# Attention in 64-row chunks: TensorE's straight-line code becomes a loop of six trips, the gate products move behind it, and each pass ends with the next chunk's scores

## The edit

TensorE's 36 chunks become a loop of six trips with six chunks written out in each. The waits inside compare with register values that are worked out from the trip number (three values for each chunk). Every chunk now has a cross and a state product, also where the state is zero or isn't needed. The order of the chunks goes by gate groups of six, and batches take turns, so VectorE saves and restores the running state of the batch that is left. The rings of QKV have six slots. The five gate groups are multiplied behind the loop, each is copied once by ScalarE, and 15 selection products with a 0/1 table add the four partial results and transpose them; VectorE copies the result once. In a chunk the order is now state, keys, cross, out, scores of the next chunk, in place of state, keys, scores, cross, out. VectorE pads the gate weights before its first mask.

```diff
+CHUNKS = B * NC
+TRIPS = CHUNKS // RING
+SPLIT = W // C
+ORDER = ([(0, c) for c in range(SPLIT)] + [(1, c) for c in range(SPLIT)] +
+         [(0, c) for c in range(SPLIT, NC)] + [(2, c) for c in range(2 * SPLIT - NC)] +
+         [(1, c) for c in range(SPLIT, NC)] + [(3, c) for c in range(2 * SPLIT - NC)] +
+         [(2, c) for c in range(2 * SPLIT - NC, NC)] + [(3, c) for c in range(2 * SPLIT - NC, NC)])
+assert len(ORDER) == CHUNKS and SPLIT == RING
...
-        GATES = ((0, 0, 5), (0, 1, 14), (1, 0, 20), (2, 0, 26), (1, 1, 29), (2, 1, 35))
+        GATES = [(g // 2, g % 2, SPLIT * g + SPLIT - 1) for g in range(NG)]
+        GBANK, LOGITS = (1, 7, 6, 2, 3), 4
...
+            def load_chunk(n):
+                if n >= RING:
+                    sp.wait_ge(s_stp, n - RING + 1)
+                sp.dma_start(QKV[n % RING][:, :, :, :], qkv[ORDER[n][0], ORDER[n][1]]).then_inc(s_qkv[n % RING], 16)
...
-                if n in (19, 21, 23, 25):
-                    first_x_term((19, 21, 23, 25).index(n))
+            for n in range(CHUNKS):
+                decay_q(n)
+                decay_v(n)
+                if n in (18, 20, 22, 24):
+                    first_x_term((18, 20, 22, 24).index(n))
+            nc.gpsimd.memset(cp[:, 0:1], 0.0).then_inc(s_qT, 2)
+            nc.gpsimd.memset(cp[:, 1:2], 0.0).then_inc(s_vd, 1)
...
-            def gate_copy(g, part):
-
-                at = bank[GB[g]]
-                if part == 0:
-                    act.wait_ge(s_gate, g + 1)
-                    if g > 0:
-                        act.wait_ge(s_gsum, 2 * g)
-                    nc.scalar.activation(GS[:, :], at[2 * SQ:P, 0:W], ACT.Copy).then_inc(s_gcopy, 1)
-                else:
-                    act.wait_ge(s_gsum, 2 * g + 1)
-                    nc.scalar.activation(GS[0:SQ, :], at[SQ:2 * SQ, 0:W], ACT.Copy).then_inc(s_gcopy, 1)
+            def gate_copy(g):
+
+                act.wait_ge(s_gate, g + 1)
+                nc.scalar.activation(GS[g][:, :], bank[GBANK[g]][:, 0:W], ACT.Copy).then_inc(s_gcopy, 1)
...
+            for g in range(NG - 1):
+                gate_copy(g)
...
+                (b, c), (b1, c1) = ORDER[n], ORDER[n + 1]
+                old, new = ST[n % 3], ST[(n + 1) % 3]
+                dve.wait_ge(s_st, n + 1)
+                if b1 == b:
+                    dve.wait_ge(s_sk, n + 2)
+                    nc.vector.tensor_tensor(new[:, :, :, :], old[:, :, :, :], SK[n % 3][:, :, 0:2, :],
+                                            ALU.add).then_inc(s_st, 1)
+                    return
+                if c1 > 0:
+                    ins = nc.vector.tensor_copy(new[:, :, :, :], SV[b1 % 2][:, :, :, :])
                 else:
-                    dve.wait_ge(s_st, states(n))
-                    ins = nc.vector.tensor_tensor(ST[(c + 1) % 3][:, :, :, :], ST[c % 3][:, :, :, :],
-                                                  SK[n % 3][:, :, 0:2, :], ALU.add)
+                    ins = nc.vector.memset(new[:, :, :, :], 0.0)
+                if c < NC - 1:
+                    link(ins)
+                    dve.wait_ge(s_sk, n + 2)
+                    ins = nc.vector.tensor_tensor(SV[b % 2][:, :, :, :], old[:, :, :, :], SK[n % 3][:, :, 0:2, :],
+                                                  ALU.add)
                 ins.then_inc(s_st, 1)
...
-            def gate_sum(g, part):
-
-                rows, at = (2 - part) * SQ, bank[GB[g]]
-                dve.wait_ge(s_gcopy, 2 * g + part + 1)
-                nc.vector.tensor_tensor(at[0:rows, 0:W], at[0:rows, 0:W], GS[0:rows, :], ALU.add).then_inc(s_gsum, 1)
...
+            def gate_tokens():
+
+                dve.wait_ge(s_sel, 1)
+                nc.vector.tensor_copy(LX[:, 0:(NG - 1) * TPB, 0:E],
+                                      bank[LOGITS][:, 0:(NG - 1) * TPB * E].rearrange("p (t e) -> p t e", e=E)
+                                      ).then_inc(s_lgt, 1)
...
+            dve.wait_ge(s_wgz, 1)
+            dve.wait_ge(s_wg1, 16)
+            nc.vector.tensor_copy(wgp[:, :, 0:E], wgraw[:, :, :]).then_inc(s_wgh, 1)
             mask(0)
             state(0)
-            for n in range(B * NC):
-                if n < B * NC - 1:
+            for n in range(CHUNKS):
+                if n < CHUNKS - 1:
                     mask(n + 1)
-                if n + 1 < B * NC and (n + 1) % NC < NC - 1:
+                if n + 1 < CHUNKS - 1:
...
-                if n == 4:
-                    dve.wait_ge(s_wgz, 1)
-                    dve.wait_ge(s_wg1, 16)
-                    nc.vector.tensor_copy(wgp[:, :, 0:E], wgraw[:, :, :]).then_inc(s_wgh, 1)
-                for g in range(NG - 1):
-                    if n in (GATES[g][2] + 3, GATES[g][2] + 4):
-                        gate_sum(g, n - GATES[g][2] - 3)
-                    if n in (GATES[g][2] + 5, GATES[g][2] + 6):
-                        k0 = 2 * (n - GATES[g][2] - 5)
-                        gate_tokens(g, range(k0, k0 + 2))
...
+            w1_sums_lo(0)
+            gate_tokens()
...
-            def chunk(n):
-                c = n % NC
-                if n + 1 < B * NC and (n + 1) % NC < NC - 1:
-                    state(n + 1)
-                if n + 3 < B * NC:
-                    keys(n + 3)
-                if n + 1 < B * NC:
-                    scores(n + 1)
+            def gate(g):
+
+                sb, half, n = GATES[g]
+                for a in range(ND):
+                    last = mm(bank[GBANK[g]][SQ * a:SQ * a + SQ, 0:W], wgp[:, a, :], Xf[sb][:, a, half, :],
+                              start=True, stop=True, skip_group_check=True)
+                last.then_inc(s_gate, 1)
+
+            def tokens_first(g):
+
+                pe.wait_ge(s_gcopy, g + 1)
+                for t in range(TPB):
+                    at = (g * TPB + t) * E
+                    last = mm(bank[LOGITS][:, at:at + E], GS[g][:, t * P:(t + 1) * P], pick, start=True, stop=True,
+                              skip_group_check=True)
+                return last
+
+            def last_gate():
+
+                sb, half, _ = GATES[NG - 1]
+                for a in range(ND):
+                    at = 2 * SQ * (a % 2)
+                    last = mm(bank[RB][at:at + SQ, 0:W], wgp[:, a, :], Xf[sb][:, a, half, :],
+                              start=(a < 2), stop=(a >= 2), skip_group_check=True)
+                last.then_inc(s_gate, 1)
+
+            def chunk(trip, j):
+
+                n = trip * RING + j
+                for ahead in range(1, 4):
+                    pe.to_reg(n + ahead)
+                pe.wait_ge(s_id, 16)
+                pe.wait_ge(s_vd, n + 2)
+                pe.wait_ge(s_sk, n + 2)
+                state((j + 1) % RING)
+                pe.wait_ge(s_id, 16)
+                pe.wait_ge(s_qT, n + 3)
+                keys((j + 2) % RING)
+                pe.wait_ge(s_id, 16)
                 pe.wait_ge(s_x, n + 2)
-                if c > 0:
-                    pe.wait_ge(s_st, states(n))
-                    for a, half, o in quads:
-                        heads = slice(DH * o, DH * o + DH)
-                        last = mm(bank[OB[half]][heads, a * C:(a + 1) * C], ST[c % 3][heads, half, a, :],
-                                  QT[n % RING][heads, 2 * a + half, :], start=(a == 0), stop=False,
-                                  skip_group_check=True)
-                    last.then_inc(s_cross, 1)
-                pe.wait_ge(s_vd, n + 1)
+                pe.wait_ge(s_st, n + 1)
+                for a, half, o in quads:
+                    heads = slice(DH * o, DH * o + DH)
+                    last = mm(bank[OB[half]][heads, a * C:(a + 1) * C], ST[j % 3][heads, half, a, :],
+                              QT[j][heads, 2 * a + half, :], start=(a == 0), stop=False, skip_group_check=True)
+                last.then_inc(s_cross, 1)
+                pe.wait_ge(s_id, 16)
+                pe.wait_ge(s_cross, n + 1)
                 pe.wait_ge(s_pt, n + 1)
-                if c > 0:
-                    pe.wait_ge(s_cross, states(n))
                 for a, half, o in quads:
                     rows = slice(C * half, C * half + C)
-                    last = mm(bank[OB[half]][DH * o:DH * o + DH, a * C:(a + 1) * C], VD[n % RING][rows, a, o, :],
-                              PT[n % 2][rows, o, a, :], start=(c == 0 and a == 0), stop=True, skip_group_check=True)
+                    last = mm(bank[OB[half]][DH * o:DH * o + DH, a * C:(a + 1) * C], VD[j][rows, a, o, :],
+                              PT[j % 2][rows, o, a, :], start=False, stop=True, skip_group_check=True)
                 last.then_inc(s_o, 1)
-
-
+                scores((j + 1) % RING)
 
             pe.wait_ge(s_x, 2)
             for i in range(WARM):
                 mm(bank[0][:, 0:P], ST[0][:, 0, :, :].rearrange("p a d -> p (a d)"),
                    ST[0][:, 1, :, :].rearrange("p a d -> p (a d)"), start=True, stop=True)
+            pe.wait_ge(s_id, 16)
+            pe.wait_ge(s_qkv[0], 16)
```

(194 more changed lines are left out.)

20 lines of the change are left out of this document (removed).

## The computation

```python
def _attn_ref(q, k, v):                      # (4, 8, 576, 64)
    scores = scale * np.matmul(q, k.transpose(0, 1, 3, 2))
    gamma = 1.0 - 2.0 ** (-5.0 - np.arange(H))
    Dmat = np.where(rel >= 0, gamma[:, None, None] ** rel[None, :, :], 0.0)
    return np.matmul(scores * Dmat, v)
def _moe_ref(x, w_gate, w1, w2):             # N, D, E, F = 2304, 512, 8, 1024
    logits = x @ w_gate
    P = np.exp(logits - logits.max())
    for _ in range(8):
        P /= P.sum(1, keepdims=True) + 1e-09
        P /= P.sum(0, keepdims=True) + 1e-09
        P *= N / E
    for e in range(E):
        out += P[:, e:e + 1] * (np.maximum(x @ w1[e], 0.0) @ w2[e])
def _moe2_ref(x, w_gate, w1, w2):            # the same sizes
    e = np.argmax(x @ w_gate, axis=1)        # one expert per token
    out[t] = softmax(x @ w_gate)[t, e] * (np.maximum(x[t] @ w1[e], 0.0) @ w2[e])
```

## Baseline

| what | value |
|---|---|
| profiled execution, its time and its span | 1910.71 us, 1908.9 us |
| median of three runs | 1911.84 us |
| PE busy over the span | 1866.7 us (98%) |
| first cross, out or keys work to last out of attention | about 12 to 104.8 us |
| PE busy from 20 to 60 us | 28.55 of 40 us |
| PE busy from 60 to 100 us | 30.00 of 40 us |
| PE busy from 140 to 180 us | 40.00 of 40 us |
| granted TensorE clock 20 to 60, 60 to 100, 100 to 140 us | 1.00, 0.96, 0.96 |
| L1600 PE gate products, 40 instructions to 110 us | 4.3 us busy |
| one gate group, 8 instructions, at 52.92 us | 0.85 us |
| L1581 PE warm-up products, 128x128x128, 13 instructions | 1.7 us busy |
| L1038 DVE gate sums, ten instructions | 5.4 us busy |
| L1051 DVE gate transposes, 24 instructions | 6.5 us busy |
| L772 and L775 ACT gate copies, ten instructions | 4.8 us busy |

### Its profile

One profiled execution on the slowest core, in us unless ns is written; L12 is line 12 of the kernel. 1 busy time (PEld: TensorE's weight loads), 2 busy tenths in 40 slices (PEclk: granted clock), 3 DMA queues, 4 the chain that ended last, 5 costly groups with the idle time before them and its releaser, 6 DMA issues. The chain is left out here.

```text
span 1908.9 us, 33504 instructions
## 1 busy us (share of the span) xinstructions
PE 1866.7 (98%) x12142; PEld 1676.6 (88%) x12142; DVE 1198.4 (63%) x2215; ACT 660.6 (35%) x1150; POOL 1091.8 (57%) x938
## 2 busy tenths in 40 slices
PE   6789999999999999999999999999999999999997
PEld 6679989999999999999999999999999999888997
DVE  3676666665667778775565677877756565533533
ACT  3443343333334333333333433333333332323221
POOL 5756666665677667666666776666766663211111
PEclk9999999999999999999999999999999999999999
DMA  5424445555554222221221222222223223412752
GB/s 187 134 73 134 156 148 157 164 165 159 158 158 144 67 67 83 72 89 57 74 80 66 66 78 67 83 67 67 89 88 102 96 72 111 149 44 73 260 176 70
DMA packets 123151, 207.54 MB, mean 109 GB/s; under 512 B 8798, under 2 KB 58334, under 8 KB 123040
## 3 DMA queue, kind: packets, MB, share of 16 engines
q1 hardware_dynamic: 118000, 190.51, 31.0%
q0 software_dynamic: 5040, 15.51, 2.4%
HBM read 157.85 MB, written 49.19 MB: 108 GB/s over the span
## 5 line engine op out<-in xcount | busy, mean ns | idle before, releaser
L1302 DVE SCALAR_TENSOR_TENSOR acc<-pair,Pw,acc 128x512 f32<-128x512 f32 x516 | 386.1, 751 | 233.6 <-PE pair L1640 221.9
L1640 PE MATMUL pair<-W2H,HL 128*128 128x512 f32 x1152 | 450.1, 391 | 0.0
L1639 PE MATMUL pair<-W2L,HH 128*128 128x512 f32 x1152 | 450.0, 391 | 0.0
L1638 PE MATMUL pair<-W2H,HH 128*128 128x512 f32 x1152 | 449.3, 390 | 0.5 <-DVE acc L1296 0.5
L616 POOL TENSOR_TENSOR W1L<-w1raw,W1H 128x512 fp32r<-128x512 f32 (+1 forms) x190 | 192.0, 1031 | 325.3 <-ACT W1H L786 325.3
L1615 PE MATMUL pair<-XHa,W1H 128*128 128x384 f32 x960 | 322.0, 335 | 1.9 <-issue 1.5
L1617 PE MATMUL pair<-XLa,W1H 128*128 128x384 f32 x960 | 321.5, 335 | 0.0
L1619 PE MATMUL pair<-XHa,W1L 128*128 128x384 f32 x960 | 321.4, 335 | 0.0
L809 ACT ACTIVATE HH<-c 128x384 fp32r<-128x384 f32 x288 | 150.9, 526 | 488.6 <-PE pair L1640 324.2
L1640 PEld LDWEIGHTS pair<-W2H,HL 128*128 128x128 f32 x1152 | 216.2, 188 | 45.3
L1638 PEld LDWEIGHTS pair<-W2H,HH 128*128 128x128 f32 x1152 | 216.4, 188 | 43.1 <-DVE acc L1296 0.7
(11 more groups left out here) (214 smaller groups left out, 2922.7 us busy)
## 6 DMA issues: line engine op xcount, KB each, us to landing
w1raw<-in_moe_w SPq DMA_DIRECT2D x96, 512.0 KB, 4.5
w2raw<-in_moe_w SPq DMA_DIRECT2D x96, 512.0 KB, 3.7
sorted_rows<-blank SPq DMA_DIRECT2D x147, 257.0 KB, 3.9
Wa<-in_moe_w SPq DMA_DIRECT2D x7, 2048.0 KB, 8.5
Wb<-in_moe_w SPq DMA_DIRECT2D x7, 2048.0 KB, 9.6
QKV<-qkv SPq DMA_DIRECT2D x36, 384.0 KB, 3.6
nxt<-sorted_rows POOLq DMA_DIRECT2D x23, 257.0 KB, 3.0
Wa<-in_moe_w SPq DMA_DIRECT2D x4, 512.0 KB, 3.4
```

The costliest lines, as they stand in the source:

```text
L1302: ins = nc.vector.scalar_tensor_tensor(tile, psum, weight, tile, ALU.mult, ALU.add)
L1638: mm(dst, HH[:, h, tok], W2H[s][:, m, :], start=(m == 0), stop=False)
L1639: mm(dst, HH[:, h, tok], W2L[s][:, m, :], start=False, stop=False)
L1640: last = mm(dst, HL[:, h, tok], W2H[s][:, m, :], start=False, stop=(m == 1))
```

## On the chip

Run time went down by 0.82%.

The changed kernel takes 1895.58 us (median of four runs, 1893.82 to 1896.91) beside 1911.74 us before: a ratio of 0.9918 with a 95% interval of 0.9901 to 0.9935. That is faster by about 16 us, and 3 us outside the predicted range. The profiled execution took 1895.73 us.

The account below looks back on a forecast made before the run. TensorE sets the pace in the first 105 us, through idle gaps and each chunk's round from out to cross. Terms -13 + 5 + 5 + 4 + 4.5 - 3 = +2.5 us gave 1914 us, range 1899 to 1930 us.

Parts of the forecast that it names:

- gaps are late code, worth about 13 us: TensorE's first 105 us: 16.1 us idle in 17 gaps is late straight-line code; a six-trip loop keeps about 3, saving 13.
- new sequencer work in the round, 5 us: Between out and next cross: three register values and more separate waits per chunk are exposed, 0.15 us each, 5 us in all.
- five branches, 5 us: TensorE's chunk loop: five branches back cost about 1 us each, 5 us added.
- forecast loss of 2.5 us: Whole kernel: the sum -13 + 5 + 5 + 4 + 4.5 - 3 = +2.5 us, about 1914 us; chance of slower 0.40.
- four chunks with cross and state, 4 us: TensorE's chunks: four more have cross and state, at most 0.7 + 0.46 us each, 4 us added.
- small waits: TensorE's chunks: gate work that VectorE and ScalarE no longer do takes perhaps 3 us of small waits off.
- The 15 selection products: Behind the loop: some 30 instructions at 0.13 us, with the wait for the last gate copy, 4.5 us added.
- The moved gate products: Gate products on TensorE only move behind the loop, costing 4.3 us either way.
- The warning on the slow side: Loop body of six chunks: if it doesn't stay on the core, every trip refetches it, 13 us stay, about 1927 us.

## Looking back

### Why the prediction was wrong

**The main cause.** The loop of six trips takes away the time in which TensorE waits for its own code. With the six trips written out and all else as changed, the kernel took 1927.8 us, 0.7% more than the kernel before; with the loop it took 1895.6 us, 0.8% less. That is some 30 us, and the rest of the change costs 14 us on straight-line code (1927.8 beside 1914.2 us of the kernel before, timed together). Idle time of TensorE with nothing to wait for was 16.4 us in the attention stage before, 26.6 us with the trips written out, and 3.7 us with the loop; the instruction queue moved 23, 24 and 6 packets from 5 to 130 us. Each of the 18 gaps before ended 2.2 to 2.9 us after the start of such a packet, and in the loop, where none was moved between 27.7 and 89.8 us, no such gap fell.

**Read rightly: gaps are late code, worth about 13 us.** The prediction took the 16.1 us of gaps for straight-line code that comes late and wanted 13 us back. The gaps fell from 16.4 to 3.7 us, by 12.7 us. In straight-line code most of them come 4.0 to 4.8 us apart, for instance at 19.61, 23.76 and 28.42 us, and a packet of the instruction queue is 0.34 MB / 21 = 16 KB. The Trainium skill, page Runtime: NRT & Kernel Launch, section Instruction fetch mechanics, states refills in blocks of 16 KiB, with which this agrees. It also calls the cost of a block boundary mostly hidden; the 16.4 us of gaps here say otherwise for TensorE on 64x64 products, and the measurement decides.

**The step that failed: new sequencer work in the round, 5 us, and five branches, 5 us.** The prediction held that sequencer work, that is register values, waits and branches, is exposed in the round, and charged 5 us for it and about 1 us for each branch; neither price came from a row. These 10 us turned a gain into the forecast loss of 2.5 us. A round of the changed kernel takes 1.80 us, as long as a clean round before, so register values and waits added nothing. The branches were mis-sized: a round with one takes 2.11 us, 0.31 us more, 1.6 us for five. The mechanism that the prediction named isn't void. Twenty more waits in each chunk, two to an instruction (TensorE ran 360 wait instructions more in 36 chunks), lengthened the round from 1.80 to 2.70 us and the kernel by 30 us. The change just doesn't bring much of it: the scores at the end of the pass need no wait of their own. Putting them back, with one more set of waits, left most rounds at 1.80 us and cost 0.8 us up to the last gate group. That last gate group is the first piece of work that stands at the same place of both programs.

**Also too dear: four chunks with cross and state, 4 us.** One round of the kernel before without a cross (out at 57.03, next at 58.65 us) took 1.62 us, 0.45 us of it a wait for ScalarE's copy. So a cross lengthens a round to 1.80 us by 0.18 to 0.63 us, and four of them are 0.7 to 2.5 us. What the added state products cost was not separated.

**Left out of the sum: what followed the stage, 3.4 us.** Before, TensorE had one more gap of 1.55 us just after the first dense products, and the products behind it stood 0.32 us apart in place of 0.17, up to 110.6 us; the granted clock from 108 to 112 us was 0.66. That gap too ended 2.3 us after the start of a packet of instructions, so it is late code as well. After the change there was no such gap, the clock stayed at 1.00, and the stretch from the first dense product to the last gate group took 5.4 us in place of 8.8. The forecast had counted gaps only up to the end of the chunks.

**About right: selection and small waits.** The 15 selection products cost 3.4 us (89.69 to 93.06 us), where 4.5 us were charged. Of the small waits 3 us were hoped for. From the first out on, the waits for ScalarE and the mask fell from 2.8 to 0.6 us; whether the missing gate work or the new order did that was not separated. Another 2.0 us before, 0.17 us each between cross and out, are put down to VectorE and GpSimd, but seventeen other rounds have the same 0.17 us for the cross product itself, and a clean round took 1.80 us before and after. The moved gate products took 3.4 us in one piece, against five times 0.85.

**The sum again, from the traces:** -12.7 (gaps) + 1.6 (branches) + 0.7 to 2.5 (extra chunks) + 3.4 (selection) - 2.2 (small waits) - 0.9 (gates in one piece) - 3.4 (start of the dense experts) = -13.5 to -11.7 us. Two terms are missing in it. The changed kernel has its first out 1.4 us later (13.76 for 12.38 us). And a gap costs more than its idle time: the round with a gap of 1.07 us took 3.11 us, 1.31 more than 1.80, and seven such rounds lost 0.22 to 0.32 us beyond their gaps; for sixteen gaps fewer that is an estimate of 4.2 us. With both the sum is -16.3 to -14.5 us, and 15.1 us were measured at the last gate group.

**The warning on the slow side was sound, but for other bodies.** A body that doesn't stay was to give 1927 us. With 18 chunks in the body the kernel took 1928.4 us and with 12 chunks 1937.4 us; 27 and 28 packets were fetched, and with 12 chunks the branches back cost 6.4 and 6.6 us of idle time. That the first of these times is so near to 1927 us is in part luck: the prediction added the lost 13 us to its own 1914 us, while the same work written out without any loop took 1927.8 us. With six chunks, 960 matrix instructions and weight loads, the body stays. The same section of the Trainium skill states 128 KiB or 2048 instructions for TensorE. Six chunks agree with it. Twelve have 1,920 matrix instructions and weight loads and some waits, just about that size, and were fetched anew, so it isn't a size to be filled.

**What stays open.** Why the rest of the change costs 14 us on straight-line code is only partly shown. With the trips written out the chunks end at 115.0 us, against 104.8 us before, though the five gate groups, 4.3 us, are no longer among them; the gaps grew by 10.2 us, from 16.4 to 26.6 us. One of them, 4.06 us, fell behind a burst of loads, and its packet of instructions started 7.9 us after the one before it. The gates and the selection behind it ran in part at a granted clock of 0.55, with 5.67 us for the gates in place of 3.43. That gate groups among the chunks give the code time to catch up is argued, not shown. For it speaks that the packets that started at 29.8 and 53.7 us, beside the groups at 30.12 and 52.92 us, left no gap, and that the next gaps behind the groups at 52.92, 67.15 and 93.02 us were 0.35, 0.42 and 0.28 us. Against it, the group at 82.76 us was followed by the longest gap of all, 2.27 us.

### What to carry to other kernels

Where a tuned engine idles for a microsecond at even distances with nothing to wait for, and the instruction queue moves a packet in each such distance, the code itself is late: put the work in a loop whose body stays on the core (here six chunks did and twelve didn't), and check the packets afterwards. A loop whose body is too long gains nothing: two trips of 18 chunks took as long as the trips written out (1928.4 and 1927.8 us), three trips of 12 took 10 us more. Price branches and waits from a run rather than by feeling: here a branch to code that stays cost 0.31 us, one to code that doesn't 6.4 to 6.6 us, and a wait instruction with nothing to wait for 0.09 us once the sequencer was the limit.

### What the hardware showed unexpectedly

- The gaps of late code keep step with the instruction queue: all eighteen of the kernel before, and the one of 1.55 us behind them, ended 2.2 to 2.9 us after the start of a 16 KB packet. The longest ones came where a packet started late: 2.27 us in the kernel before with 5.7 us between two starts, 4.06 us with the six trips written out and 7.9 us between two starts.
- Waits on an event long past aren't free on TensorE: ten instructions of two waits each in a round of 160 short matrix instructions and weight loads took the round from 1.80 to 2.70 us.
- A late piece of code costs twice: after the idle time of 4.06 us, with the six trips written out, the granted clock was 0.55 to 0.60, and the next 40 instructions took 5.67 us in place of 3.43.
- Three trips of 12 chunks were slower than two of 18 (1937.4 and 1928.4 us): both fetch everything anew, and three trips have one branch back more, which idles 6.4 us.
